# Second pass of a two-pass expert layer: its first products by Strassen's algorithm over two steps, with x through device memory

**Trace summary.** The page is one execution under the profiler, slowest core; times in us unless marked ns, Lnnn a source line. Parts: engine busy times, 40 slices in busy tenths (PEclk is TensorE's granted clock), DMA queues, the critical chain, the costliest instruction groups (busy, mean ns, idle before and its releaser), DMA issues.

```text
span 878.8 us, 15318 instructions
## 1 busy us (share of the span) xinstructions
PE 873.3 (99%) x5851; PEld 726.0 (83%) x5851; DVE 479.9 (55%) x823; ACT 315.7 (36%) x544; POOL 139.5 (16%) x181
## 2 busy tenths in 40 slices
PE   9999999999999999999999999999999999999998
PEld 7888888888888888888888888888888888888897
DVE  8898688767676666554455443342442433433423
ACT  6743333333323333332445443233332233233222
POOL 2253344322442232331000000000000000000000
PEclk9999999999999999999999999999999999999999
DMA  8656335433262432211122000200200200200201
GB/s 264 196 143 163 95 95 131 107 83 90 80 154 60 104 93 58 59 50 47 62 99 82 1 0 1 37 1 1 36 0 0 36 0 0 36 0 0 37 0 37
DMA packets 94177, 55.74 MB, mean 63 GB/s; under 512 B 67920, under 2 KB 84656, under 8 KB 94128
## 3 DMA queue, kind: packets, MB, share of 16 engines
q1 hardware_dynamic: 94128, 55.06, 24.4%
HBM read 46.13 MB, written 8.91 MB: 63 GB/s over the span
## 4 chain that ended last, share of the span: by engine, by line
PE 94%; DMA 2%; DVE 1%; SPq 1%; issue 1%; ACT 0%; ACTq 0%
PE bank L1022 15%; PE bank L1023 14%; PE bank L1024 14%; PE bank L1048 13%; PE bank L1049 13%; PE bank L1052 13%; PE bank L1120 2%; PE bank L1101 2%; PE bank L1131 1%; PE bank L1064 1%; PE bank L1062 1%; PE bank L1063 1%; DMA unit_in<-rkv_tm 1%; PE bank L1109 1%; DMA x<-w 1%
## 5 line engine op out<-in xcount | busy, mean ns | idle before, releaser
L1022 PE MATMUL bank<-x_hi,w_hi 128*128 128x512 f32 (+1 forms) x570 | 223.6, 392 | 0.1
L1024 PE MATMUL bank<-x_hi,w_lo 128*128 128x512 f32 (+1 forms) x570 | 222.0, 390 | 0.0
L1023 PE MATMUL bank<-x_lo,w_hi 128*128 128x512 f32 (+1 forms) x570 | 222.0, 389 | 0.0
L566 ACT CAST g_hi<-g 128x512 fp32r<-128x512 f32 x192 | 119.3, 621 | 284.1 <-PE bank L1052 221.9
L1048 PE MATMUL bank<-g_hi,w_hi 128*128 128x512 f32 x528 | 206.0, 390 | 0.0
L1052 PE MATMUL bank<-g_hi,w_lo 128*128 128x512 f32 x528 | 205.4, 389 | 0.0
L1049 PE MATMUL bank<-g_lo,w_hi 128*128 128x512 f32 x528 | 205.4, 389 | 0.0
L767 DVE TENSOR_TENSOR g<-g,bank 128x512 f32<-128x512 f32 x96 | 65.9, 687 | 226.0 <-ACT g L560 226.0
L774 DVE TENSOR_TENSOR g_lo<-g,g_hi 128x512 fp32r<-128x512 f32 x192 | 141.9, 739 | 3.7 <-ACT g_hi L566 3.7
L1022 PEld LDWEIGHTS bank<-x_hi,w_hi 128*128 128x128 f32 x570 | 107.0, 188 | 23.1 <-issue 0.3
L1024 PEld LDWEIGHTS bank<-x_hi,w_lo 128*128 128x128 f32 x570 | 107.0, 188 | 22.3
(11 more groups left out here) (139 smaller groups left out, 666.8 us busy)
## 6 DMA issues: line engine op xcount, KB each, us to landing
unit_in<-rk_fm SPq DMA_DIRECT2D x21, 448.0 KB, 4.5
unit_in<-w SPq DMA_DIRECT2D x9, 768.0 KB, 4.4
unit_in<-rkv_tm SPq DMA_DIRECT2D x20, 288.0 KB, 4.5
unit_in<-rkv_tm SPq DMA_DIRECT2D x40, 144.0 KB, 4.4
x<-w SPq DMA_DIRECT2D x7, 768.0 KB, 7.6
unit_in<-w_fm SPq DMA_DIRECT2D x22, 226.2 KB, 4.3
passing<-tmp SPq DMA_DIRECT2D x16, 256.0 KB, 2.0
keys_tok<-passing SPq DMA_DIRECT2D x64, 64.0 KB, 2.6
```

Of the source, the lines that this page charges most:

```text
L566: nc.scalar.copy(g_hi[:, p, :], g[:, p, :]).then_inc(ghi_done, 1)
L1022: nc.tensor.matmul(h_ps[j % 2][:, :], wh, xh, start=k == 0, stop=False)
L1023: nc.tensor.matmul(h_ps[j % 2][:, :], wh, xl, start=False, stop=False)
L1024: last = nc.tensor.matmul(h_ps[j % 2][:, :], wl, xh, start=False, stop=k == KT - 1)
```

**Timings so far.**

- time, median of 3 runs: 880.49 us
- lowest and highest of the 3: 879.84 and 2254.69 us
- span of the profiled execution: 878.8 us
- TensorE (PE) matmuls, busy: 873.3 us (99%), 5851 matmuls
- VectorE (DVE) busy: 479.9 us (55%)
- ScalarE (ACT) busy: 315.7 us (36%)
- GpSimd (POOL) busy: 139.5 us (16%), nothing after 400.2 us
- granted TensorE clock: 1.00 in every stretch
- chain that ended last: TensorE 94% of the span

**Task.**

```python
# r, k, v, w: (4, 8, 768, 48); u: (8, 48)
for t in range(S):                                   # recurrent attention
    cur = np.einsum('bhd,bhe->bhde', u[None] * kt, vt)
    y[:, :, t] = np.einsum('bhd,bhde->bhe', rt, state + cur)
    state = wt[:, :, :, None] * state + np.einsum('bhd,bhe->bhde', kt, vt)
x = y.transpose(0, 2, 1, 3).reshape(3072, 384)
h = x @ w_in1                                        # (384, 2048): first pass
x = (h * np.clip(h + 3.0, 0.0, 6.0) / 6.0) @ w_out1  # (2048, 384)
h = x @ w_in2                                        # second pass
return (h / (1.0 + np.exp(-h))) @ w_out2
```

**Change tried.** Only the second pass and its preparation change. Steps are taken in pairs, and so are tiles. For a pair of tiles and a pair of steps, the 2 by 2 blocks over the first two contraction pieces are multiplied in seven products instead of eight, by Strassen's algorithm in Winograd's form; the third piece is multiplied as before, in four. That makes 11 products, or 33 matmuls, where there were 36; the 36 matmuls of the sums stay. GpSimd forms the sums and differences of weights (`weights_mixed`) and of x (`x2_mixed`), and the low parts of x (`x2_low`). VectorE adds the products of a group together (`added_up`). Each step's x is stored to device memory by a DMA on ScalarE's queue (`keep_x2`) and loaded back in pairs (`load_x2`). Step 0 and step 1 come back during the last step of the first pass, and the weight loads are ordered against these transfers. The raw weights now stage in `x2` instead of `unit_in`, in two slots instead of three. All six steps are transposed and stored in 12 pieces each, so `last_sums` is gone.

```diff
-STAGE1, STAGE2 = 2, 3
+STAGE1, STAGE2 = 2, 2
+SLOT = KT * NT
+SUPER, GROUPS = STEPS // 2, FT // 2
+FIRST_GATED = FT * STEPS
+P1, C11, P6, P7, P5, C21, C12 = range(1, 8)
+PRODUCTS = 7
+U2, U3, MIX22, MIX21, MIX12 = range(1, 6)
+MIXES = 5
+X1A, X2A, X3A, X1D, X2M, X2N, X3D, X12, X2B, X3B = range(10)
+OPERANDS = 10
+FIRST_ORDER = (X1A, X2A, X3A, X1D, X2M, X2N, X3D, X12, X3B, X2B)
+LATER_ORDER = (X1A, X2A, X3A, X2M, X12, X1D, X2N, X3D, X3B, X2B)
+FREE_BEHIND = {X1A: P1, X2A: C11, X3A: C11, X2M: P6, X12: P7, X1D: P5, X2N: C21, X3D: C21, X2B: C12, X3B: C12}
+W11, W12, W13, WS3, W22, W23, WS1, WS2, WS4 = range(9)
 FIRST_STAGE = [0, 1, 2, 0, 1, 0, 1, 0]
...
+        LAST_WHI_SLOTS = {7: 0, 9: 1, 11: 2, 13: 3}
+        GROUP_WHI = {1: (4,), 2: (5, 6), 4: (7,)}
+        LAST_X_SLOTS = {4: FIRST_ORDER[0:3], 5: FIRST_ORDER[3:7]}
+        LATE_X = FIRST_ORDER[7:]
+        FILLED_BEHIND = {0: LATER_ORDER[0:1], 1: LATER_ORDER[1:4], 2: LATER_ORDER[4:6], 3: LATER_ORDER[6:8], 4: LATER_ORDER[8:10]}
...
+                elif i == CHUNKS:
+                    sp.wait_ge(x2_kept_out, 16 * (STEPS - 1))
+                elif i == CHUNKS + 1:
+                    sp.wait_ge(x_low, 3)
...
             sp.wait_ge(y_full, B * STEPS)
+            sp.wait_ge(x2_kept_out, 32)
+            for c in range(2):
+                load_x2(c)
             for i in range(CHUNKS, 2 * CHUNKS):
                 load_raw(i)
-            with sp.Fori(0, STEPS - 1) as c:
-                to = out[bass.ds(c, 1)].rearrange("o (x j) b d -> (o j) b x d", j=Q)
-                for m in range(KT):
-                    sp.wait_ge(turned_out, KT * c + m + 1)
-                    for a in range(P // Q):
-                        sp.dma_start(to[:, :, :, m * P + a * Q:m * P + a * Q + Q],
-                                     out_blocks[a * Q:a * Q + Q, m, :].rearrange("j (b x i) -> j b x i", b=B, i=Q)).then_inc(stored, 16)
-            c = STEPS - 1
-            for m in range(B):
-                if m % 2 == 0:
-                    sp.wait_ge(sums_a, 2 * STEPS + 3 + m // 2)
-                else:
-                    sp.wait_ge(sums_v, STEPS + 2 + m // 2)
-                sp.dma_start(out[c, :, m, :], out_sb[:, m, :]).then_inc(stored, 16)
-            sp.wait_ge(stored, 16 * (1 + STORES * (STEPS - 1) + B))
+            sp.wait_ge(*split(2 * CHUNKS - 1))
+            load_x2(2)
+            sp.wait_ge(x2_kept_out, 16 * STEPS)
+            load_x2(3)
+            store_blocks(0)
+            store_blocks(1)
+            sp.wait_ge(x_low, 2 * OPERANDS)
+            load_x2(4)
+            load_x2(5)
+            for c in range(2, STEPS):
+                store_blocks(c)
+            sp.wait_ge(stored, 16 * (1 + KT * STORES * STEPS))
...
+            def weights_mixed(k):
+                raw = raw_view(CHUNKS + 2 * k).rearrange("p (r j i n) -> p r j i n", r=2, j=2, i=KT)
+                to = mixed_w[k % 2].rearrange("p (r x n) -> p r x n", r=2, x=3)
+                pool.wait_ge(*raw_landed(CHUNKS + 2 * k))
+                if k >= 2:
+                    pool.wait_ge(mixed_wlo_done, k - 1)
+                nc.gpsimd.tensor_tensor(to[:, :, 0, :], raw[:, :, 1, 0, :], raw[:, :, 1, 1, :], ALU.add).then_inc(w_mixed, 1)
+                pool.wait_ge(w_mixed, 4 * k + 1)
+                nc.gpsimd.tensor_tensor(to[:, :, 1, :], to[:, :, 0, :], raw[:, :, 0, 0, :], ALU.subtract).then_inc(w_mixed, 1)
+                nc.gpsimd.tensor_tensor(raw[:, :, 1, 0, :], raw[:, :, 0, 0, :], raw[:, :, 1, 0, :], ALU.subtract).then_inc(w_mixed, 1)
+                pool.wait_ge(w_mixed, 4 * k + 2)
+                nc.gpsimd.tensor_tensor(to[:, :, 2, :], raw[:, :, 0, 1, :], to[:, :, 1, :], ALU.subtract).then_inc(w_mixed, 1)
+
+            def x2_mixed(s):
+                x1b = x2_slot(3, 0)
+                pool.wait_ge(x2_back, 32 * (s + 1))
+                if s > 0:
+                    pool.wait_ge(stored, 16 * (1 + 2 * KT * STORES * (s - 1)))
+                nc.gpsimd.tensor_tensor(x_raw(s, X1D), x1b, x_raw(s, X1A), ALU.subtract).then_inc(x_mixed, 1)
+                pool.wait_ge(x_mixed, 5 * s + 1)
+                nc.gpsimd.tensor_tensor(x_raw(s, X2M), x_raw(s, X2B), x_raw(s, X1D), ALU.subtract).then_inc(x_mixed, 1)
+                nc.gpsimd.tensor_tensor(x1b, x_raw(s, X2B), x1b, ALU.subtract).then_inc(x_mixed, 1)
+                pool.wait_ge(x_mixed, 5 * s + 2)
+                nc.gpsimd.tensor_tensor(x_raw(s, X2N), x_raw(s, X2A), x_raw(s, X2M), ALU.subtract).then_inc(x_mixed, 1)
+                nc.gpsimd.tensor_tensor(x_raw(s, X3D), x_raw(s, X3A), x_raw(s, X3B), ALU.subtract).then_inc(x_mixed, 1)
+
+            def x2_low(s, o):
+                pool.wait_ge(x_high, x_place(s, o))
+                high = x_operand(x_hi, mixed_x_hi, o)
+                nc.gpsimd.tensor_tensor(x_operand(x_lo, mixed_x_lo, o), x_raw(s, o), high.bitcast(f32), ALU.subtract).then_inc(x_low, 1)
+
+            weights_mixed(0)
+            x2_mixed(0)
+            for o in FIRST_ORDER[0:7]:
+                x2_low(0, o)
+            weights_mixed(1)
+            for o in LATE_X:
+                x2_low(0, o)
+            weights_mixed(2)
+            weights_mixed(3)
+            for s in range(1, SUPER):
+                if s == 1:
+                    pool.wait_ge(mixed_wlo_done, CHUNKS // 2)
+                x2_mixed(s)
+                for o in LATER_ORDER:
+                    x2_low(s, o)
...
+            def keep_x2(c):
                 act.wait_ge(sums_a, 2 * c + 4)
                 act.wait_ge(sums_v, c + 2)
-                for k in range(KT):
-                    nc.scalar.copy(x_half(x_hi, c, k), x2_step(c, k)).then_inc(x2hi_done, 1)
-
-            def x_half(part, c, k):
-                return part[:, bass.ds((c % 2) * (KT * NT) + k * NT, NT)]
+                if some(c):
+                    act.wait_ge(x2_kept_out, 16 * c)
+                nc.scalar.dma_start(x2_saved[bass.ds(c, 1)].rearrange("o p n -> (o p) n"), x2_kept(c)).then_inc(x2_kept_out, 16)
+
+            def x2_high(s, o):
+                if s == 0:
+                    act.wait_ge(x2_back, 32)
+                    act.wait_ge(x_mixed, 5)
+                    act.wait_ge(hidden_full, FT * (STEPS if o in LATE_X else STEPS - 1))
+                else:
+                    act.wait_ge(x_mixed, 5 * (s + 1))
+                    act.wait_ge(product_full, PRODUCTS * (GROUPS * s - 1) + FREE_BEHIND[o])
+                nc.scalar.copy(x_operand(x_hi, mixed_x_hi, o), x_raw(s, o)).then_inc(x_high, 1)
...
+            for j in range(2, FT - 1):
                 tile(FT * c + j, j, ACT.Relu)
-                if j == 3:
-                    x2_hi(0)
-                if j % 2 == 1 and j >= 5:
-                    whi(CHUNKS + (j - 5) // 2)
-
-            tile(FT * STEPS, 0, ACT.Sigmoid)
-            gate(FT * STEPS + 1, 1, ACT.Sigmoid)
...
+            def group(G):
+                s, q = G // GROUPS, G % GROUPS
+                chunks = GROUP_WHI.get(q, ()) if s == 0 else ()
+                filled = FILLED_BEHIND if q == GROUPS - 1 and s < SUPER - 1 else {}
+                act.wait_ge(product_full, PRODUCTS * G + P1)
+                nc.scalar.copy(kept_p1, h_ps[0][:, :]).then_inc(p1_kept, 1)
+                if G == 0:
+                    for o in LATE_X:
+                        x2_high(0, o)
+                for i in chunks[0:1]:
+                    second_whi(CHUNKS + i)
+                ghi(gated_no(G, 0) - 1, 1)
+                for o in filled.get(0, ()):
+                    x2_high(s + 1, o)
+                swish(G, 0)
+                for o in filled.get(1, ()):
+                    x2_high(s + 1, o)
+                ghi(gated_no(G, 0), 0)
+                for i in chunks[1:]:
+                    second_whi(CHUNKS + i)
+                for o in filled.get(2, ()):
+                    x2_high(s + 1, o)
+                swish(G, 1)
+                ghi(gated_no(G, 1), 1)
+                if G == 0:
+                    sums_out(STEPS - 1)
+                for o in filled.get(3, ()):
+                    x2_high(s + 1, o)
+                swish(G, 2)
+                swish(G, 3)
+                if G == 0:
+                    keep_x2(STEPS - 1)
+                for o in filled.get(4, ()):
+                    x2_high(s + 1, o)
+                ghi(gated_no(G, 2), 0)
+
+            for G in range(SUPER * GROUPS):
...
+            def added_up(G, part, other, into):
+                in_bank = {U2: P6, U3: P7, MIX22: P5, MIX21: C21, MIX12: C12}[part]
+                dve.wait_ge(product_full, PRODUCTS * G + in_bank)
+                nc.vector.tensor_tensor(into, other, h_ps[0 if part in (MIX22, MIX12) else 1][:, :], ALU.add).then_inc(mix_done, 1)
...
+            def group(G):
+                s, q = G // GROUPS, G % GROUPS
+                chunks = GROUP_WHI.get(q, ()) if s == 0 else ()
+                evicted = s - 1 if q == 0 and s > 0 else None
+                glo(gated_no(G, 0) - 1, 1)
+                dve.wait_ge(p1_kept, G + 1)
```

(265 more changed lines are left out.)

115 lines of the change are left out of this document (53 added, 62 removed).

**Predicted.** The prediction took TensorE to bound the second pass and summed 880.5 - 16.3 + 8 + 1 + 6 = 879.2 us, stated as 880.0 for small waits, range 868 to 891.

**Outcome.** Slower: a run takes 1.0% more time than it did.

The changed kernel takes 889.12 us (median; 888.31 to 889.42) against 880.49 us before. The ratio is 1.0102, with a 95% interval of 1.0087 to 1.0117: about 1% slower. The single run of 2254.69 us of the kernel before is left out of the ratio, and no record explains it. The profiled execution spans 887.5 us against 878.8 us, a difference of 8.7 us.

The account below looks back on a forecast made before the run.

Parts of the forecast that it names:

- 72 matmuls fewer: Second pass: 3 matmuls from each of 24 groups come off the path that sets the end, 16.3 us less.
- stall in the last step of the first pass: Start of the second pass: ScalarE waits about 10 us for GpSimd, TensorE has under 2 us in hand; 8 us more.
- slots and groups that also split weights: Second pass, steady state: added work stays hidden, with 1 us allowed for groups that also split weights.
- tail behind the last matmul: Kernel end: six transposes and 24 narrow stores after the last sums; tail grows from 3.0 to about 9 us, 6 more.
- allowance for small waits: Where pairs of steps meet: small waits, for which the sum of 879.2 us was raised to 880.0.

**Why the prediction was wrong.**

The forecast was 880.0 us, no change, with a range of 868 to 891. The kernel got 1% slower, 889.12 us. The saved matmuls came as forecast. They were outweighed by two pieces of time in which TensorE does nothing, and the forecast had the larger of them, the tail, at less than half its size. The tail makes 7.7 of the 9.3 us between the forecast sum and the measured one.

| term, us | forecast | measured |
|---|---|---|
| 72 matmuls fewer, 0.2267 each | -16.3 | -16.3 |
| stall in the last step of the first pass | +8 | +9.0 |
| slots and groups that also split weights | +1 | +0.2 |
| pace of the products | 0 | +3.0 |
| sums of the last step, 144 wide for 192 narrow matmuls | 0 | -0.8 |
| tail behind the last matmul | +6 | +13.7 |
| allowance for small waits | +0.8 | none seen |
| sum | -0.5 | +8.8 (the spans differ by 8.7) |

**The main cause is the tail.** In the kernel before, the last step's sums were made token-major and went out in four wide stores; the span ended 3.0 us after the last matmul. The change transposes and stores the last two steps together, in 24 stores of 64 KB cut into 128 byte pieces, all on one queue. It issues one every 0.67 us, 16.07 us in all, and the span ends 16.7 us after the last matmul. The end of the kernel before:

```profile
874.79 1.95 SPq L441 DMA_DIRECT2D out<-tmp  x4
...
875.42 0.34 PE L1064 MATMUL bank<-w_hi,g_lo 128*128 128x384 f32 x1
```

And the end of the changed one, the row of its 24 stores:

```profile
869.51 16.07 SPq L461 DMA_DIRECT2D out<-x  x24
```

With half of those 24 stores issued from ScalarE's queue and nothing else changed, the kernel took 882.49 us instead of 889.12, and the tail's rate rose from 96 to 181 GB/s. That takes back 6.6 of the 13.7 us; the changed kernel with its last step token-major again was not run.

**Where the forecast went wrong here:** its term of +6 us for the tail, which measured +13.7, read the DMA share of the stores as their duration. A fifth of a 22 us slice was taken for 4.4 us of stores per step. But the share is a mean over 16 engines, and these stores run at a share of about a half, so they last about twice that: 12 of the last 24 take 8.0 us. The engines had room for more, as the run with two queues showed; one queue took 0.67 us for each store. The kernel before already showed it. The stores of its first step, and windows over them (the last three numbers are clock, DMA share and GB/s):

```profile
553.29 10.63 SPq L433 DMA_DIRECT2D out<-tmp  x12
```
```profile
555.00:557.00 2.00, 2.00 (x11) 1.65 (x10) 1.29 (x2) 0.58 (x2) 0.00 (x0) 1.00 0.52 77
557.00:559.00 2.00, 2.00 (x10) 1.66 (x9) 0.00 (x0) 0.56 (x2) 0.00 (x0) 1.00 0.49 77
559.00:561.00 2.00, 2.00 (x10) 1.68 (x9) 1.29 (x2) 0.58 (x2) 0.00 (x0) 1.00 0.40 59
561.00:563.00 2.00, 2.00 (x10) 1.65 (x10) 0.00 (x0) 0.64 (x2) 0.00 (x0) 1.00 0.49 73
563.00:565.00 2.00, 2.00 (x11) 1.65 (x10) 1.29 (x2) 0.50 (x2) 0.00 (x0) 1.00 0.62 93
```

These 12 took 10.63 us from the first issue to the end of the last, 2.4 times the 4.4. There they cost nothing, as the next step's matmuls cover them. At the end nothing covers them.

**The stall was forecast by its mechanism and nearly by its size.** The forecast had ScalarE stand at a cast of x until GpSimd has made the combined weights and x, and it stood there 8.4 us. GpSimd starts only when step 4's x has been stored and the first weights have been loaded behind it. The forecast had GpSimd done at 444.5 us, and it was at 443.1. The forecast took 8 us of idle time, and TensorE idled 6.8 us (7.0 by the distance of the starts). It lacked what follows: the granted clock is 0.50, the 1.2 GHz level, from 444.3 to 451.1 us, and ten matmuls cost 2.0 us more. That 8 comes so near to the 9.0 in all is in part luck, as two errors offset each other. With those casts moved behind later tiles, and nothing else, the kernel took 881.3 us instead of 889.12.

**A term that was missing:** matmul starts of the second pass are 0.2285 us apart on average instead of 0.2267, 3.0 us over 1683 matmuls. Nearly all of the surplus, on average up to 0.009 us at one place of a group, sits at the products that read the separately stored combined weights or combined x, at the start just ahead of them and at a few behind them. It is absent at the one product of each group that takes combined weights and a combined x which were both made in place among the plain ones; its three matmuls start 0.227 us apart. With those operands replaced by plain ones, in the same order, the distance was 0.2268 us, without three single ones of 0.33 to 0.34 us. So being combined is not enough to make an operand slow. What it is in the separate tensors stays open; moving them by at most 124 bytes left the mean at 0.2284 us.

**What held:** the 16.3 us of saved matmuls are real. The steady state hides all of the added work of VectorE, ScalarE and GpSimd: from 500 to 800 us no two matmul starts are more than 0.3 us apart. With the later casts and the two queues together the kernel took 875.16 us, a ratio of 0.9943 (0.9926 to 0.9959) to the kernel before.

**What to carry to other kernels.**

Price a tail by the time in which one queue issues such stores in the middle of the kernel, plus the landing of the last, never by a mean DMA share, and ask what a regrouping puts behind the last matmul: work on pairs also doubles what is left over at the end. One wait in the wrong slot of an in-order engine took back 9.0 of the 16.3 us gained in matmuls, so place a new consumer where its slowest producer is surely done. When stores in small pieces end the kernel, share them between the queues of two engines.

**What the runs showed of the hardware that was not expected.**

Two queues moved the same narrow stores at 181 GB/s where one moved 96. The Trainium skill, in Perfetto Trace Analysis under DMA Optimizations, says that balancing DMAs across engines that can issue them may help where the making of descriptors is the limit, and the trace agrees that it helped: 24 issues back to back on one queue took 16.07 us, and 12 on each of two took 8.5. That the making of descriptors was the limit is not shown, but the rows point to the issuing: a store took 0.67 us of its queue where it landed 2.2 us after its issue began, and 0.68 us where it landed after 2.8. The Trainium skill's page DMA: Bandwidth & Descriptors, under Issuing engines are not separate DMA queues, says that issuing on several engines saves only the time of issuing, which is usually small beside the transfer. Here a store's issue was 0.67 us of the 2.2 us to its landing, and the kernel gained 6.6 us, as two queues that issued at nearly the old pace moved nearly twice the data.

A stall of TensorE cost more than its length: it stood from 440.2 to 447.0 us, the granted clock fell to 0.50 at 444.3 us and was back at 1.00 at 451.1, and ten matmuls took 4.3 us instead of 2.3.

Back-to-back matmuls of one shape are not always equally far apart: 0.2268 or 0.2285 us on average, by which tensors they read.
